# Attention values per head on halves of the array's columns, and the split of x in one instruction per step

### What is the reference?

```python
scores = scale * np.matmul(q, k.transpose(0, 1, 3, 2))        # mask: 0 <= q - k < 64
attn = softmax(where(mask, scores, -1e9))
x = np.matmul(attn, v)               # the part that the change is in
x = x.transpose(0, 2, 1, 3).reshape(2304, 512)
h = np.maximum(np.maximum(x @ w1, x @ w2), x @ w3)            # 512 -> 768
y = h @ w_out                                                 # 768 -> 512
h = y @ w_in                                                  # 512 -> 2048
g = where(h >= 1, h, where(h <= -1, 0, (h + 1) ** 2 / 4))
out = g @ w_out2                                              # 2048 -> 512
```

### What was edited?

Each block's product with v becomes two, one for each head. Head 0 uses v's columns 0 to 63 and writes partitions 0 to 63; head 1 uses columns 64 to 127 and writes partitions 64 to 127. The moving operand of each is that head's 64 queries. So the result of a step is a dense 128x256 tile, in which ScalarE and VectorE make the parts of x in one instruction each, not two. The waits on x count one per step, not two.

```diff
-    scores_in, o_ps = ([w[:, i * 512:(i + 1) * 512].rearrange("p (b n) -> p b n", b=NB) for i in range(2)] for w in wide[0:2])
+    scores_in = [wide[0][:, i * 512:(i + 1) * 512].rearrange("p (b n) -> p b n", b=NB) for i in range(2)]
+    o_ps = [wide[1][:, i * 512:i * 512 + TOK] for i in range(2)]
...
         def values(s):
             pe.wait_ge(v_in[s % BUFS], 16 * (s // BUFS + 1))
             pe.wait_ge(p_copied, s + 1)
-            after(pe, x_lo, 2 * (s - 1))
+            after(pe, x_lo, s - 1)
             for b in range(NB):
-                mm = pe.matmul(o_ps[s % 2][:, b, :], v2[:, s % BUFS, b, :], pT[:, s % 2, b * P:(b + 1) * P],
-                               start=True, stop=True, skip_group_check=True)
+                for h in range(2):
+                    rows, _ = diagonal(h)
+                    at = b * P + h * BLK
+                    mm = pe.matmul(o_ps[s % 2][rows, b * BLK:(b + 1) * BLK], v2[:, s % BUFS, b, rows],
+                                   pT[:, s % 2, at:at + BLK], start=True, stop=True, skip_group_check=True)
             mm.then_inc(valued, 1)
...
         def x_hi_of(s):
             act.wait_ge(valued, s + 1)
-            for h in range(2):
-                rows, cols = diagonal(h)
-                hi(x_of(s, 0)[rows, :].rearrange("p (b n) -> p b n", b=NB), o_ps[s % 2][rows, :, cols]).then_inc(x_hi, 1)
+            hi(x_of(s, 0), o_ps[s % 2]).then_inc(x_hi, 1)
...
         def x_lo_of(s):
-            for h in range(2):
-                rows, cols = diagonal(h)
-                dve.wait_ge(x_hi, 2 * s + h + 1)
-                lo(x_of(s, 1)[rows, :].rearrange("p (b n) -> p b n", b=NB), o_ps[s % 2][rows, :, cols],
-                   x_of(s, 0)[rows, :].rearrange("p (b n) -> p b n", b=NB)).then_inc(x_lo, 1)
+            dve.wait_ge(x_hi, s + 1)
+            lo(x_of(s, 1), o_ps[s % 2], x_of(s, 0)).then_inc(x_lo, 1)
```

More of the change, by code:

```diff
@@ L426, in _ @@
                 weights(i)
-        sp.wait_ge(x_lo, 2 * ALL_STEPS)
+        sp.wait_ge(x_lo, ALL_STEPS)
         sp.dma_start(stage[:, 0:C1 * DM].rearrange("p (c n) -> p c n", c=C1),
@@ L520, in layer1 @@
                 if gr == 0:
-                    pe.wait_ge(x_lo, 2 * step_at(t, kc + 1, 0))
+                    pe.wait_ge(x_lo, step_at(t, kc + 1, 0))
                 if t == 0 and c == 0:
@@ L706, in y_part @@
                 hi(to, t_sums[:, (1, 2, 0, 1)[m - 2], :, :]).then_inc(t_hi, 1)
-        act.wait_ge(x_lo, 2 * ALL_STEPS)
+        act.wait_ge(x_lo, ALL_STEPS)
         with act.Fori(0, 1) as t:
@@ L1033, in _ @@
                 weights_lo(*divmod(i, KC))
-        pool.wait_ge(x_lo, 2 * ALL_STEPS)
+        pool.wait_ge(x_lo, ALL_STEPS)
         pool.wait_ge(l1_done, GROUPS * (L1_TILES - 1))
```

### Where does the old version spend its time?

One profiled execution on the slowest core, in us unless ns is written; L12 is line 12 of the kernel. 1 busy time (PEld: TensorE's weight loads), 2 busy tenths in 40 slices (PEclk: granted clock), 3 DMA queues, 4 the chain that ended last, 5 costly groups with the idle time before them and its releaser, 6 DMA issues.

```text
span 779.2 us, 11601 instructions
## 1 busy us (share of the span) xinstructions
PE 761.1 (98%) x4104; PEld 685.7 (88%) x4104; DVE 349.1 (45%) x803; ACT 348.2 (45%) x845; POOL 308.9 (40%) x242
## 2 busy tenths in 40 slices
PE   5899999999999999999999899999999999999998
PEld 4899888888888888999998799889988998899896
DVE  4573244233333302352334564474666365357434
ACT  6673533553453220254344464455554346345431
POOL 2870111111111051055316682375777267247322
PEclk9999999999999999999999999999999999999999
DMA  7933232123110030011001011002221002201302
GB/s 234 313 99 101 57 99 58 54 80 88 44 41 15 15 121 1 1 54 54 0 1 54 28 55 56 1 0 82 55 67 43 1 0 77 87 1 46 117 1 81
DMA packets 40372, 46.37 MB, mean 60 GB/s; under 512 B 20992, under 2 KB 21888, under 8 KB 40320
## 3 DMA queue, kind: packets, MB, share of 16 engines
q1 hardware_dynamic: 40320, 45.69, 19.2%
HBM read 37.81 MB, written 7.86 MB: 59 GB/s over the span
## 4 chain that ended last, share of the span: by engine, by line
PE 94%; DMA 1%; DVE 1%; POOL 1%; issue 1%; SPq 0%; ACT 0%; DVEq 0%
PE wide L525 29%; PE wide L597 25%; PE bank L577 23%; PE wide L550 8%; PE wide L493 4%; PE wide L511 4%; PE bank L503 2%; DMA h<-moe_w_dram 1%; POOL w3s L1006 1%; DMA raw<-w_dram 0%; DVE part_in L954 0%; DVE h1s L816 0%; DMA q<-q_dram 0%; SPq L397 0%; POOL gT L1006 0%
## 5 line engine op out<-in xcount | busy, mean ns | idle before, releaser
L525 PE MATMUL wide<-xT,w 128*128 128x512 f32 (+1 forms) x1080 | 238.1, 374 | 0.0
L525 PEld LDWEIGHTS wide<-xT,w 128*128 128x128 f32 x1080 | 185.6, 189 | 31.5
L597 PE MATMUL wide<-w4s,gT 128*128 128x512 f32 x864 | 210.5, 393 | 0.0
L577 PE MATMUL bank<-yT,w3s 128*128 128x384 f32 x1008 | 189.1, 338 | 2.2 <-POOL w3s L1006 2.2
L597 PEld LDWEIGHTS wide<-w4s,gT 128*128 128x128 f32 x864 | 161.7, 188 | 31.3
L577 PEld LDWEIGHTS bank<-yT,w3s 128*128 128x128 f32 x1008 | 179.1, 189 | 8.1 <-POOL w3s L1006 2.6
L1006 POOL TENSOR_TENSOR gT<-g,gT 128x384 fp32r<-128x384 f32 x96 | 104.5, 1100 | 180.7 <-ACT gT L614 180.7
L739 ACT ACTIVATE g_sq<-g_sq,half 128x384 f32<-128x384 f32 x96 | 58.0, 614 | 127.1 <-DVE g_sq L941 126.7
L1014 POOL TENSOR_TENSOR prob<-prob,row_inv 128x512 f32<-128x512 f32 x36 | 38.2, 1062 | 188.0 <-DVE row_inv L838 187.9
L929 DVE TENSOR_TENSOR pu<-bank,pu 128x384 f32<-128x384 f32 x72 | 40.1, 558 | 144.8 <-PE bank L577 138.1
L855 DVE TENSOR_TENSOR h<-wide,h 128x512 f32<-128x512 f32 (+1 forms) x60 | 38.3, 638 | 89.6 <-PE wide L525 88.4
(11 more groups left out here) (53 smaller groups left out, 602.9 us busy)
## 6 DMA issues: line engine op xcount, KB each, us to landing
v<-v_dram SPq DMA_DIRECT2D x36, 256.0 KB, 2.7
raw<-w_dram SPq DMA_DIRECT2D x16, 512.0 KB, 3.8
k<-k_dram SPq DMA_DIRECT2D x16, 288.0 KB, 3.5
h<-moe_w_dram SPq DMA_DIRECT2D x12, 384.0 KB, 7.5
q<-q_dram SPq DMA_DIRECT2D x32, 128.0 KB, 3.6
part_dram<-o_sb SPq DMA_DIRECT2D x12, 256.0 KB, 2.1
part_in<-part_dram SPq DMA_DIRECT2D x2, 1536.0 KB, 7.4
out_dram<-part_in SPq DMA_DIRECT2D x11, 256.0 KB, 2.0
```

The lines of the kernel that those rows point to most:

```text
L525: mm = pe.matmul(acc[gr % 2][:, 0:cols], w123[:, wp, w, kc, c * P:(c + 1) * P], xT[:, x_side(t), xp, kc, 0:cols], start=(kc == x == 0), st ...
L577: mm = pe.matmul(bank[:, 0:MTOK], w3s[j % HALF_F][:, wp, W_OF[m], kc * P:(kc + 1) * P], yT[:, m, yp, kc, :], start=(m in (0, 1, 3) and kc ...
L597: mm = pe.matmul(acc4[b], gT[:, k, gp, tb * P:(tb + 1) * P], w4s[pair_f(g) % HALF_F][:, wp, f, :], start=(first and x == 0), stop=(last an ...
```

### How long did it take before?

| | us |
|---|---|
| median of three runs (lowest, highest) | 781.24 (779.77, 781.55) |
| the profiled execution: its time, its span | 781.03, 779.2 |
| TensorE busy (matmul) | 761.1, 98% |
| VectorE, ScalarE, GpSimdE busy | 349.1, 348.2, 308.9 |
| the chain that ended last: share of TensorE | 94% |
| in it: products with v (L511), scores (L493) | 4%, 4% |
| TensorE's idle time before L511 | 4.2 |

### Faster or slower?

Run time stayed within half a per cent, down by 0.46%.

| | before | after |
|---|---|---|
| median of four runs, us (lowest, highest) | 781.39 (779.77, 783.04) | 778.09 (776.68, 778.52) |
| span of the profiled execution, us | 779.2 | 776.5 |

The ratio is 0.9954, with a 95% interval of 0.9937 to 0.9971. So the change is worth 0.3 to 0.5%, 2 to 3.5 us.

The account below looks back on a forecast made before the run. The prediction took TensorE, busy 98% of the span, as the bound. Overlapping halves less weight loads and shape changes gave 0.15 us per step, 5 us over 36 steps; with conversions 6 to 7 us, hence 775 us, range 766 to 790.

Parts of the forecast that it names:

- TensorE alone counts: Whole kernel: TensorE, busy 98% of the span and holding 94% of the chain of waits, sets the end; VectorE and ScalarE have slack.
- the conversions: Parts of x on ScalarE and VectorE: two instructions become one, some 0.4 us per step and engine, worth 1 to 2 us.
- The halves overlap: Products with v: both array halves work at once, two streams of 8 records need 0.63 us, 0.4 us less per step.
- the prediction's losing case: Products with v: 16 records run one behind another, 8 us plus a few for shape changes, about 790 us; slower: 0.34.
- The price of a record: Products with v: 131 ns per record of 128 columns before; 52 + 27 = 79 ns per record of 64 columns after.
- The changes of shape: Two changes per step between full and halved array, with one-by-one weight loads, take back part of 0.4 us, leaving 0.15.

### Why was the prediction right?

I had forecast 775 us, faster, from 766 to 790; it was 778.09, a gain of 3.3 us and not 6.2. The main cause is the one forecast: products for two heads on the two halves of the array run side by side, so that a step's products cost TensorE 0.62 us from start to start and not 0.89. TensorE is busy 98% of the span, so what it saves counts. But of the 0.42 us that the overlap itself gives, only a fifth, 0.08 us a step, was kept, since each step must change the array's shape twice.

**TensorE alone counts: right.** With the conversions in one instruction and the products as before (the instruction reads the first head's columns for both heads), the kernel took 781.97 us, 1.002 of before, though VectorE and ScalarE did 15 us less each. With the products on halves and the conversions in two again it took 778.69 us, 0.9969. I had given the conversions 1 to 2 us "at the start"; they brought nothing that could be measured, and that term was wrong.

**The halves overlap: right, and shown.** In the kernel after, two records start 6 to 7 ns apart, one on each half, and after the first such pair one comes every 58 ns, so 29 ns a record. With the eight products of a step in another order, all of one head and then all of the other, records mostly came one by one, still 58 ns apart, and the kernel took 788.82 us, 10.7 more. The average was 50 ns a record there, because three of the sixteen started 4 to 6 ns from another; by their spacing, the second head's first records beside the first head's last. That this comes within 1.2 us of the prediction's losing case ("the halves do not overlap", 790 us) is chance: the halves did still overlap in part, and the price of a record was another. The Trainium skill, "TensorEngine Tiling (Array Packing)", section "Key Properties", says that different tiles can load weights and multiply in parallel; the 29 against 58 ns agree.

**The price of a record: wrong, though the sum hardly noticed.** For the kernel before I had divided 1.05 us by eight records, 131 ns; that counts the last record's whole length, and from start to start the eight take 0.89 us, 111 ns each. For the narrow ones I had taken 27 ns plus 0.81 ns per streamed column, 79 ns for 64 columns. With the moving operand cut to 64 columns and the stationary left at 128 a record cost 106 to 108 ns, as good as one with 128, and the kernel took 812.52 us. With a stationary operand of 64 columns it cost 58 ns on one half. What counted in these small products was the width of the stationary operand, which I did not have in the sum. The Trainium skill, "TensorE: Matmul & The Clock Gate", section "LDWEIGHTS (loading the stationary operand)", has the load's time go by that width, columns / 1.2 in ns; an estimate by that page is 107 ns for 128 columns and 53 for 64, and the measured spacings, 111 and 58 ns, lie 4 to 5 ns above it.

So narrow loads gain nothing by themselves: 16 x 58 ns = 0.94 us in a row, against 0.89 for the eight wide ones. Side by side it is 16 records at 29 ns, 0.47 us (64 records in one go took 2.02 us and 16 took 0.62, which is 29 ns for each of the 48 more). The 0.42 us between 0.89 and 0.47 is what I had forecast (1.05 - 0.63 = 0.42), by two errors of 0.16 us that cancelled. That agreement is luck; the overlap is not.

**The changes of shape: named, but too small.** I had left 0.4 - 0.15 = 0.25 us for them and for weight loads. They cost 0.34 to 0.35 us. This is read from the stretch of 31 steps that runs from the first layer's sixth group to the second layer, 280.99 us before and 278.54 after. When 14 of its 31 stretches on halves were done away with, by doing two steps' products back to back, it fell by 4.72 us, 0.337 each; when 7 more went, by 2.47 us, 0.353 each; and one needless half product per step cost the kernel before 0.455 us a step, of which its two records are 0.12. Start to start times tell where it goes: 0.07 us before the products, 0.15 us in them and behind them (0.62 less 16 x 29 ns: the second pair of records starts 107 ns behind the first, and the next work 0.15 us behind the last record), and 0.12 us in the scores and the group that follow, whose first weights are no longer loaded ahead. So 0.42 - 0.34 = 0.08 us a step remain, 2.45 us over the 31 steps. That is the larger part of the 3.3 us. The Trainium skill, "TensorEngine Tiling (Array Packing)", section "Key Properties", says that changing the tiling mode drains the engine; the trace agrees, with the weight loads idle for 0.35 us at the change.

**What was not forecast.** TensorE's one wait at the start of the second layer fell from 1.2 to 0.3 us, 0.9 us of the gain. It waits for VectorE, which waits for weights from memory. These came 3.8 us after their issue in the kernel before (336.89 to 340.67) and 3.5 us after it in the kernel after (336.20 to 339.72); and VectorE's instruction behind it took 3.09 us in the one and 2.55 in the other. All four traces with the plain whole-array products have the long wait, all others the short one, that with narrow products on the whole array too. So neither halves nor conversions make it, and the cause stays open.

The start of the kernel, where TensorE waits for memory and for the first softmax, moves the span by up to 3.3 us between executions of one kernel: the sixth group began at 37.87, 39.10 and 41.20 us in the kernel before, at 39.91, 40.17 and 40.87 in the kernel after. In the kernel before, the later it began, the longer TensorE had been granted 1.2 and not 2.4 GHz (none, 3.4 and 6.8 us in the three traces). In the kernel after it was 6.8 us in all three, and none of its 17 timed executions had a mean granted clock above 0.996, which 33 of 69 of the kernel before did. At the same mean clock the change is worth 3.7 to 4.3 us, so the clock takes part of the gain back. Why the kernel after keeps the low clock longer was not tested. The spans of two single traces, one of each kernel, differ by anything from -0.2 us (776.9 against 777.1) to 4.6 us (780.2 against 775.6), so single traces do not tell the kernels apart; medians do.

### What carries over to other kernels?

Halves of the array pay where a stationary operand is 64 columns wide, neighbouring matmuls lie on different halves, and the stretch is long enough. Narrow operands in a row on one half do not: 0.94 us for sixteen records against 0.89 for the eight wide ones. Each entry and exit cost 0.34 us here against 0.42 us gained in 16 records, so a stretch of one step's products kept 0.08 us. Gather such work before you count on it: the same products two steps at a time made the gain 0.8% (774.07 us), four at a time 1.2% (771.5 us), with no arithmetic saved. Read short dense work from start to start over the neighbours too; the busy time of the changed group alone promised four times the gain.

### What was not expected of the hardware?

- In float32 products, halving the streamed columns from 128 to 64 left a record at 106 to 108 ns (from 111) while the stationary operand was 128 columns wide. Halving the stationary operand made it 58 ns on one half, and alternating halves 29 ns.
- A change between the whole and the halved array, there and back, cost 0.34 to 0.35 us of TensorE's time, and shows in the profile as idle "issue" time of the weight loads (0.35 us before the products) and as a later start of the work behind.
- The kernel with its products on halves was never granted a mean clock above 0.996 (17 executions); the kernel before was in 33 of 69. What sets it was not tested.
- Outside the first 40 us and one short dip of the clock at about 437 us in some traces, TensorE's times repeat to 0.01 us over 280 us in different executions, so that such a stretch tells changes of 0.1% apart where the times of whole executions of the kernel before scatter by 0.7% (778.58 to 784.29 us).
